# Two up-product groups moved into the last attention slots, the first weight split spread over the last head pair, and the first root table loaded earlier

## The edit

The first two of the 64 up groups are made in the last eight attention slots, three products a slot, between the turn of a chunk and the product with V. ScalarE reads the first group in slot 198 of 201, behind the last pair's reciprocals in its bank, and runs a one-column root in slot 194, so that the root's table is loaded there. The eight weight pieces on ScalarE go to every third slot of the last pair from its second slot on, instead of eight consecutive slots from its fifteenth; on GpSimd four of them come ahead of the seventh pair's scaling. Buffers are laid out so that the first temporaries lie clear of memory that attention still uses. `parts` and `up` are otherwise only moved.

```diff
--- before.py
+++ after.py
@@ -208,8 +208,8 @@
         put = Map(shared)
         gh = [put(f"gh{i}", [P, QF // P, HALF], F32R) for i in range(2)]
         gl = [put(f"gl{i}", [P, QF // P, HALF], F32R) for i in range(2)]
-        ha = [put(f"ha_{i}", [P, HALF], F32) for i in range(TEMPS)]
-        hw = [put("hw_0", [P, HALF], F32)]
+        ha, hw, hp, seed = [[put(f"{x}_0", [P, HALF], F32)] for x in ("ha", "hw", "hp", "hseed")]
+        ha.append(put("ha_1", [P, HALF], F32))
...
+        ha += [put(f"ha_{i}", [P, HALF], F32) for i in range(2, TEMPS)]
+        hw.append(put("hw_1", [P, HALF], F32))
         temps = put.at
-        hp, seed = [[put(f"{x}_{i}", [P, HALF], F32) for i in range(TEMPS)] for x in ("hp", "hseed")]
+        hw += [put(f"hw_{i}", [P, HALF], F32) for i in range(2, TEMPS)]
+        for x, name in ((hp, "hp"), (seed, "hseed")):
+            x += [put(f"{name}_{i}", [P, HALF], F32) for i in range(1, TEMPS)]
...
+        table_warm = sem("table_warm")
...
-        W_AT = 14
+        W_AT, W_STEP = 1, 3
+        EARLY_UP = NSCORE * 2 + 1
+        EARLY_PARTS = NSLOT - 3
...
-            scale_x(NPAIR - 2)
-
             def w_piece(n, p_):
 
                 pool.wait_ge(w_hi, 8 * n + p_ + 1)
                 dh, dl, src = (wih[n % 2], wil[n % 2], wi_raw) if p_ < 4 else (woh[n % 2], wol[n % 2], wo_raw)
                 pool.tensor_tensor(dl[:, p_ % 4, :], src[:, p_ % 4, :], dh[:, p_ % 4, :].bitcast(F32), ALU.subtract).then_inc(w_lo, 1)
 
-            for p_ in range(8):
+            for p_ in range(4):
+                w_piece(0, p_)
+            scale_x(NPAIR - 2)
+            for p_ in range(4, 8):
                 w_piece(0, p_)
...
                     if n == 0:
                         act.wait_ge(scores_ready, 12 * (NPAIR - 1))
+                        for o in range(2):
+                            act.wait_ge(s_op[1][o], op_landed(NPAIR - 1, o))
...
+            def parts(n):
+
+                j, hb = n % TEMPS, ps[:, n % HBANKS, 0:HALF]
+                act.wait_ge(h_ready, n + 1)
+
+                if n >= TEMPS:
+                    act.wait_ge(gl_done, n - TEMPS + 1)
+                act.activation(ha[j][:, :], hb, ACT.Abs).then_inc(h_read, 1)
+                act.activation(hp[j][:, :], hb, ACT.Identity, scale=coef[:, 9:10], bias=coef[:, 8:9]).then_inc(h_read, 1)
+                act.wait_ge(h_read, 2 * n + 1)
+                act.activation(hw[j][:, :], ha[j][:, :], ACT.Identity, scale=coef[:, 7:8], bias=coef[:, 6:7]).then_inc(w_made, 1)
...
-                p_ = s - PAIR_SLOTS * (NPAIR - 1) - W_AT
-                if 0 <= p_ < 8:
+                p_, off = divmod(s - PAIR_SLOTS * (NPAIR - 1) - W_AT, W_STEP)
+                if off == 0 and 0 <= p_ < 8:
                     w_piece(0, p_)
+                if s == 2 * NSCORE + 2:
+                    act.activation(coef[:, 12:13], coef[:, 10:11], ACT.Abs_reciprocal_sqrt).then_inc(table_warm, 1)
+                if s == EARLY_PARTS:
+                    act.wait_ge(coef_made, 3)
+                    act.wait_ge(prep_out, turn_r_no(NPAIR - 1) + 1)
+                    parts(0)
...
-            act.wait_ge(coef_made, 3)
-            act.wait_ge(prep_out, turn_r_no(NPAIR - 1) + 1)
             for n in range(NSTEP * M4):
                 s, m = n // M4, n % M4
-                parts(n)
+                if n >= 1:
+                    parts(n)
                 if n >= 1:
                     root(n - 1)
...
+            def up(s, m, kts=range(KD)):
+
+                qq, bb, half = s // 4, s % 4 // 2, s % 2
+                n = s * M4 + m
+                bank = ps[:, n % HBANKS, 0:HALF]
+                if kts.start == 0:
+                    if m == 0:
+                        pe.wait_ge(w_lo, 8 * qq + 4)
+                    if n >= HBANKS:
+                        pe.wait_ge(h_used, n - HBANKS + 1)
+                wh, wl = wih[qq % 2], wil[qq % 2]
+                cols = slice(half * HALF, (half + 1) * HALF)
+                f = slice(m * P, (m + 1) * P)
+                for kt in kts:
+                    if n == 2 * M4 and kt == KD - 1:
+                        pe.wait_ge(x_lo, NPAIR)
+                    pe.matmul(bank, wh[:, kt, f], xh[bb][:, kt, cols], start=(kt == 0), stop=False)
+                    pe.matmul(bank, wh[:, kt, f], xl[bb][:, kt, cols], start=False, stop=False)
+                    mm = pe.matmul(bank, wl[:, kt, f], xh[bb][:, kt, cols], start=False, stop=(kt == KD - 1))
+                if kts.stop == KD:
+                    mm.then_inc(h_ready, 1)
...
                     pv(j - 1)
                 for c in chunks_at(s):
                     turn(c)
+                m, kt = divmod(s - EARLY_UP, KD)
+                if 0 <= m < 2:
+                    if m == kt == 0:
+                        pe.wait_ge(exp_done, NSCORE - 1)
+                        pe.wait_ge(x_lo, NPAIR // 2)
+                    up(0, m, range(kt, kt + 1))
                 if j >= 0 and j % NT:
                     pv(j)
                 if prep_at(s):
...
             for s in range(NSTEP):
-                if s == 0:
-
-                    pe.wait_ge(x_lo, NPAIR // 2)
                 if s == 2:
                     pe.wait_ge(x_lo, NPAIR - 1)
                 for m in range(M4):
-                    up(s, m)
+                    if s or m >= 2:
+                        up(s, m)
                     if 0 <= s * M4 + m - DOWN_LAG < (NSTEP - 2) * M4:
                         down_all(s * M4 + m - DOWN_LAG)
...
```

More of the change, by code:

```diff
@@ L219, in build @@
         yt = [put(f"yt{i}", [P, KD, P], F32) for i in range(2)]
-        hw += [put(f"hw_{i}", [P, HALF], F32) for i in range(1, TEMPS)]
+        ha += [put(f"ha_{i}", [P, HALF], F32) for i in range(2, TEMPS)]
+        hw.append(put("hw_1", [P, HALF], F32))
         temps = put.at
-        hp, seed = [[put(f"{x}_{i}", [P, HALF], F32) for i in range(TEMPS)] for x in ("hp", "hseed")]
+        hw += [put(f"hw_{i}", [P, HALF], F32) for i in range(2, TEMPS)]
+        for x, name in ((hp, "hp"), (seed, "hseed")):
+            x += [put(f"{name}_{i}", [P, HALF], F32) for i in range(1, TEMPS)]
         put = Map(yt_at)
@@ L966, in weights_hi @@
                     act.activation(split_piece(E_HI[x], ring, k), wraw[:, x, i, :], ACT.Copy).then_inc(e_hi[x], 1)
[L968 to L978, removed]
             def root(n):
@@ L1502, in _ @@
                     turn_r(r)
[L1505 to L1524, removed]
             def down(s, t, part=slice(0, M4)):
```

## The program it belongs to

```python
def _attn_ref(q, k, v, proj):                    # q, k, v: (2, 8, 768, 64), proj: (64, 6)
    ...                                          # mask: equal 6-bit sign hashes of q and k
    scores = np.where(mask, scale * np.matmul(q, k.transpose(0, 1, 3, 2)), -1000000000.0)
    attn = np.exp(scores - np.max(scores, axis=-1, keepdims=True))
    attn = attn / (np.sum(attn, axis=-1, keepdims=True) + 1e-09)
    return np.matmul(attn, v)

def _moe_ref(x, w_in, w_out, a, b):              # x: (1536, 512), w_in: (512, 2048), w_out: (2048, 512)
    h = x @ w_in
    h2 = h * h
    P = a[0] + a[1] * h + a[2] * h2 + a[3] * h2 * h
    Q = 1.0 + np.abs(b[0]) * np.abs(h) + np.abs(b[1]) * h2
    return (P / (Q + 1e-6)) @ w_out

def _moe2_ref(x, w_gate, w1, w2):                # top-1 of 8 experts, 512 -> 1024 -> 512
    ...
```

## Where the time went without the edit

| | |
|---|---|
| median of 3 runs | 812.46 us (811.37 to 813.32) |
| profiled execution | 812.41 us, span 810.4 us |
| TensorE busy | 778.3 us (96%) |
| weight loads of TensorE (they overlap) | 689.1 us (85%) |
| VectorE / ScalarE / GpSimd busy | 562.3 / 493.8 / 457.0 us |
| chain that ended last | TensorE 87%, ScalarE 5%, issue 3%, VectorE 2%, DMA 2% |

### Its profile

One profiled execution on the slowest core, in us unless ns is written; L12 is line 12 of the kernel. 1 busy time (PEld: TensorE's weight loads), 2 busy tenths in 40 slices (PEclk: granted clock), 3 DMA queues, 4 the chain that ended last, 5 costly groups with the idle time before them and its releaser, 6 DMA issues.

```text
span 810.4 us, 13399 instructions
## 1 busy us (share of the span) xinstructions
PE 778.3 (96%) x4291; PEld 689.1 (85%) x4291; DVE 562.3 (69%) x964; ACT 493.8 (61%) x977; POOL 457.0 (56%) x405
## 2 busy tenths in 40 slices
PE   7899999999998999999999999994999999999997
PEld 5799899899996889999999999894788888888886
DVE  5788888888896787887778787975354444544551
ACT  5688878878898998778778877954123224222100
POOL 2435265265157687557547654526895659954810
PEclk9999999999999999999999999995999999999999
DMA  8898987885840760960692040074761727560110
GB/s 191 167 218 196 206 170 168 205 171 130 208 145 21 264 211 0 326 209 1 214 363 76 1 190 19 0 226 170 242 200 62 247 65 251 177 237 27 62 38 19
DMA packets 71843, 123.43 MB, mean 152 GB/s; under 512 B 33343, under 2 KB 36127, under 8 KB 67681
## 3 DMA queue, kind: packets, MB, share of 16 engines
q1 hardware_dynamic: 64176, 90.71, 41.6%
q10 hardware_dynamic: 5056, 25.56, 9.4%
q0 software_dynamic: 2544, 6.31, 2.1%
HBM read 60.26 MB, written 34.24 MB: 117 GB/s over the span
## 4 chain that ended last, share of the span: by engine, by line
PE 87%; ACT 5%; issue 3%; DVE 2%; DMA 2%; POOL 1%; POOLq 0%; SPq 0%; ACTq 0%; DVEq 0%
PE ps L1425 7%; PE ps L1521 5%; PE ps L1523 5%; PE ps L1522 5%; PE ps L1555 5%; PE ps L1556 5%; PE ps L1554 5%; PE ps L1699 4%; PE ps L1701 4%; PE ps L1700 4%; PE ps L1725 4%; PE ps L1724 4%; PE ps L1723 4%; PE ps L1412 4%; PE ps L1437 4%; PE ps L1413 4%
## 5 line engine op out<-in xcount | busy, mean ns | idle before, releaser
L800 POOL TENSOR_TENSOR split<-wraw,split 128x512 f32 (+1 forms) x112 | 140.3, 1289 | 54.2 <-ACT split L966 50.7
L966 ACT ACTIVATE split<-wraw 128x512 f32 (+1 forms) x128 | 68.9, 618 | 141.3 <-PE ps L1701 66.0
L1135 DVE TENSOR_TENSOR ptl<-ps,pth 128x512 fp32r<-128x512 f32 x144 | 98.9, 687 | 35.6 <-ACT pth L900 33.7
L900 ACT ACTIVATE pth<-ps 128x512 fp32r<-128x512 f32 x144 | 86.7, 602 | 32.4 <-PE ps L1425 32.3
L775 POOL TENSOR_TENSOR hw<-hw,ha 128x384 f32<-128x384 f32 x64 | 65.5, 1023 | 72.2 <-ACT hw L978 72.2
L1115 DVE TENSOR_REDUCE negmax<-ps 128x1 f32<-128x768 f32 x96 | 91.1, 950 | 8.9 <-PE ps L1413 8.9
L891 ACT ACTIVATE pr<-ps,negmax 128x768 f32<-128x768 f32 x96 | 86.8, 904 | 4.6 <-DVE negmax L1115 4.6
L1425 PE MATMUL ps<-cst,pr 128*128 128x128 f32 x576 | 88.1, 273 | 1.0 <-ACT pr L891 1.0
L1521 PE MATMUL ps<-xh,wih 128*128 128x384 f32 x256 | 86.2, 337 | 1.0 <-DVE hp L1169 1.0
L1523 PE MATMUL ps<-xh,wil 128*128 128x384 f32 x256 | 86.3, 337 | 0.0
L1522 PE MATMUL ps<-xl,wih 128*128 128x384 f32 x256 | 85.9, 336 | 0.0
(11 more groups left out here) (215 smaller groups left out, 2016.7 us busy)
## 6 DMA issues: line engine op xcount, KB each, us to landing
routed<-blank SPq DMA_DIRECT2D x33, 771.0 KB, 14.1
wraw<-in_moe_w ACTq DMA_DIRECT2D x24, 1024.0 KB, 5.4
wraw<-in_moe_w SPq DMA_DIRECT2D x8, 1024.0 KB, 5.4
operand<-qk_hi SPq DMA_DIRECT2D x31, 192.0 KB, 4.6
operand<-qk_hi SPq DMA_DIRECT2D x15, 384.0 KB, 5.0
operand<-qk_lo SPq DMA_DIRECT2D x30, 192.0 KB, 4.3
operand<-mask SPq DMA_DIRECT2D x14, 384.0 KB, 5.2
xg<-routed SPq DMA_DIRECT2D x19, 256.0 KB
```

The costliest lines, as they stand in the source:

```text
L800: pool.tensor_tensor(split_piece(E_LO[x], ring, k), wraw[:, x, i, :], split_piece(E_HI[x], ring, k).bitcast(F32), ALU.subtract).then_inc(e ...
L1135: dve.tensor_tensor(ptl[:, at:at + CW], ps[:, 4 + c % 2, :], pth[:, at:at + CW].bitcast(F32), ALU.subtract).then_inc(ptl_done, 1)
```

## Forecast, written ahead of the run

Bounds: the eviction chain (ScalarE, then VectorE) at the end of attention, ScalarE's start in the first MLP steps. The earlier sixth up group (3.5 us) plus the spread pieces (0.7 us) sum to 4.2 us, to 808.3 us, range 805.8 to 810.9.

## On the chip

Change in run time: -0.38%.

The changed kernel takes 809.71 us (807.04 to 810.19, 9 runs); the kernel before took 811.70 us in the same session (810.53 to 814.42, 9 runs). The ratio is 0.9962, 95% interval 0.9948 to 0.9976: 3.1 us faster, between 1.9 and 4.2 us. One of the 25 executions of the kernel before in the session of the experiments took 1556.11 us and is left out of every ratio.

What follows compares the result with a forecast made beforehand.

Steps and rivals of the forecast that it cites:

- The main cause: Behind attention: the third group's bank coming free decides; the sixth up group begins near 270.4 instead of 273.90 us.
- TensorE is full from there on: MLP from the sixth up group: about 4.1 us of products per step against 3.0 us on ScalarE, so 3.5 us last.
- attention would end about 1.3 us later: Last eight slots: 4.2 us of up products move into about 2 to 3 us of gaps, attention ending about 1.3 us later.
- the early start of the MLP: Border of attention and MLP: ScalarE is ready for the third group 3.5 us sooner, and 3.5 us should last.
- the spread of the weight pieces gives 0.7 us: Last pair: eight pieces, 4.9 us in all, use ScalarE's 0.94 us of idle per 10 us instead of a burst; 0.7 us.
- GpSimd is the limit on keeping it: Last pair's low part on GpSimd: starts at 285.18, takes 1.88 us, about 1 us before the product that needs it.
- The way to the other side: Slots to last pair's join: slowed ScalarE and late evictions make GpSimd hold the ninth group; about 813.5 us, slower 0.05.

## Looking back

### Why the prediction was right, and which terms were too large

The prediction was faster, to 808.3 us (4.2 us under the 812.46 us it started from), within 805.8 to 810.9 us. Measured were 809.71 us and a gain of 3.1 us (1.9 to 4.2). Direction, range and cause held; the forecast gain was a third too large.

**The main cause.** Behind attention ScalarE's order decides when the sixth up group may start, because that group needs the bank of the third, and the third is free only when ScalarE and VectorE have read it. Before, ScalarE read two groups, loaded the root's table (1.28 us) and made a root ahead of it; TensorE waited 0.96 us. The change moved two things together: 4.2 us of up products into the last attention slots, and the first reading and the table load into gaps of ScalarE there. In the traces the sixth up group starts 3.34 us sooner, counted from the first exponent of the last pair, and the first down product 3.35 us sooner. With ScalarE's early reading and table load undone, and the early up products and the spread of the weight pieces kept, the sixth group started only 0.54 us sooner, nearly all of it from the spread; TensorE waited 2.6 us for banks, and the time was 0.9995 of that before (0.9983 to 1.0007). With the early reading put back it was 2.05 us sooner, and with the table load too 3.34 us. So in this order the up products and the spread are worth 0.54 us, the early reading 1.51 us, and the early table load 1.29 us. Runs at one granted clock of 0.987 show the same steps: 0.6, 1.5 and 1.4 us (the last across two sessions). With the table load moved and the up products left behind attention, the first down product came 1.02 us sooner, and 0.4 us of that is the spread. So neither engine's part is worth the whole: ScalarE's move is the one that lets TensorE's count.

**That TensorE is full from there on.** Right. Between 286 and 512 us it was busy 226.00 of 226.00 us, and at the reading of the last of the 64 groups, 241 us behind the first down product, the kernel was still 3.39 us ahead.

**That attention would end about 1.3 us later.** Too small. From the last exponent to the first product behind attention it had taken 7.90 us and takes 10.18 us: 2.28 us more. The two groups account for 2.14 us (10.04 us with neither the table load nor the reading moved), so of their 4.16 us (2.08 us a group where TensorE is full) the last slots took in 2.0 us. I had put 2 to 3 us of gaps there, which no row gave: the trace before had 1.45 us of idle time in those 7.90 us, and 0.73 us of it, a wait for the last exponent, lies ahead of the first early product and stayed. The other 0.72 us was filled, and 1.3 us came out of stretches that the trace counted as busy: without the two groups' 4.16 us the matmuls of this part are busy for 5.15 us, where they had been for 6.45 us. Now TensorE is never idle from the first early product to the third up group. ScalarE's last eviction, from which its order behind attention starts, moved with the end of attention: without the spread's 0.43 us it came 2.3 us later where I had allowed 1.4 us. From there to the reading of the third group it took 3.0 us, against 3.3 us in the forecast. So the 3.5 us that I gave to the early start of the MLP came out as 3.35 - 0.43 = 2.9 us.

**That the spread of the weight pieces gives 0.7 us.** Too large: 0.43 us in the traces. With the pieces put back in a burst the first down product came 0.48 us later than in the changed kernel, yet the time, 0.9952 of before (0.9939 to 0.9966), can't be told from the changed kernel's 0.9962, so this gain is shown in single traces and by three runs of each at one clock, of two sessions (808.28 to 808.98 against 807.80 to 808.13 us). The step rested on ScalarE's 0.94 us of idle in 10 us, taken as free. It wasn't quite: with the pieces spread, ScalarE was busy 11.35 of 12 us, TensorE fell from 12.00 to 11.76 us, and half way through the pair the kernel was 0.95 us behind before it won 1.38 us back.

**That GpSimd is the limit on keeping it.** Right as a margin. Its last low part ended 1.1 us ahead of the product that needs it, as before; it moved forward with the rest, by 3.35 us.

**The way to the other side**, about 813.5 us, did not come. Its first step, that the spread pieces slow a ScalarE that is nine tenths busy, was real (0.95 us in the first half of the pair) and was won back. Its second, that the table load delays the last evictions, was real too where nothing filled the gap: with the table load moved and the up products left behind attention, TensorE waited 1.0 us for an eviction behind the load and attention ended 0.68 us later. With the up products in between, the load cost 0.12 us. Its third, that GpSimd's join of the last pair then holds the ninth group, did not occur, as the 1.1 us of margin show. The Trainium skill's page "ScalarE: Activation LUTs", section "What ACT_TABLE_LOAD costs", has a table load at about 1283 ns whatever the set; the 1.28 us here agree. The page adds about 1380 ns of drain for every switch of the set, and that these traces don't show: in the kernel before the root starts 0.01 us behind the load, and moving the load shifted the third group's reading by 1.29 us.

### What to carry to other kernels

When two stages meet, find the engine whose order releases the next stage's buffers, and move its first work and its table load forward together with the matmuls: the matmuls alone ran into 2.6 us of waits and won about 0.1 us. The Trainium skill's page "Perfetto Trace Analysis", section "Optimization Strategy", advises to interleave regimes that are bound by different engines; the traces agree, with the limit that the last slots took in only 2.0 of 4.2 us. Read the size of a gap from its rows and see which idle time lies behind the place where the new work goes: here 0.73 of the 1.45 us of idle lay ahead of it.

### What the runs showed that was not expected

**Two short waits were followed by the lower clock.** With the early up products and the spread, but neither the early reading nor the early table load, TensorE waited 0.68 us (to 266.08 us) and 1.93 us (to 272.44 us), and about 3.4 us at 1.2 GHz followed; a gain of 0.54 us turned into a loss of 0.53 us. With the table load alone put back behind attention, one wait of 1.34 us had no such effect, and neither had the one of 0.96 us before. This was seen in one execution; whether it happens in each of that kernel is not shown. The Trainium skill's page "TensorE: Matmul & The Clock Gate", Part 1, has the clock at one of two levels by how busy TensorE has been; the two rates here are those levels.

**Single runs cluster by the granted clock.** In the session of the experiments, runs of the kernel before with a mean granted clock of 0.987 took 810.74 to 811.98 us, those with 0.985 took 812.85 to 813.54 us. In its own session the changed kernel took 807.80 to 808.13 us at 0.987 and 809.71 to 810.19 us at 0.985: about 3 us less at either clock, though across two sessions. A large part of the time at the lower clock lies between routing and the first expert, where TensorE is short of work. The stretch from 550 to 575 us (mean granted clock third from the right) reads, before and after:

```profile
550.00:575.00 25.00, 14.63 (x73) 11.80 (x72) 10.68 (x48) 8.69 (x18) 18.73 (x17) 0.59 0.51 164
```

```profile
550.00:575.00 25.00, 15.38 (x79) 12.19 (x80) 11.53 (x35) 5.66 (x11) 21.32 (x19) 0.70 0.63 193
```

The changed kernel reaches this work 4.5 us sooner, so the two rows don't hold quite the same part of it. Over the whole stretch, 540 to 590 us, TensorE was at 1.2 GHz for about 20.5 us in the profiled execution before and in that with the early reading and table load undone, 17 us after and with the table load put back behind attention, and 24 us with the table load moved but the up products not, and with the pieces in a burst. Each is a single execution of another kernel, so what is chance in this and what is the kernel's stays open. A difference of 1 us between kernels is better read between two marks of the traces, or from runs at the same clock, than from medians of nine runs.
